# Transposing the halves of q and k and the remainders of the probabilities by fp32r products with an fp32r identity

## What was changed

The transposes of jobs "q", "k", "qk" and "rem" become ordinary matmuls in fp32r, with the data as the stationary operand and an fp32r identity as the moving one. The identity is made as fp32r from a zeroed scratch tile, and its bits serve as the fp32 identity for the transposes that stay. The last tile of q and k loads the last 128 rows of the head instead of the last 64, so that its rows 64 to 127 are the wanted ones; the clearing of the unused half of that tile goes, and the copies behind job "qk" read other columns. `qk_raw` becomes a tile of its own name on the same addresses as `qk_nat`.

```diff
-    ident, _ = place("ident", [P, P], F32)
+    ident_r, _ = place("ident", [P, P], F32R)
+    ident = ident_r[:, :].bitcast(F32)
...
-    qk_raw = qk_nat[:, :, :, :].bitcast(F32)
+    qk_raw, _ = place("qk_raw", [P, 2, NT, 2 * D], F32, at[0] - 2 * NT * 2 * D * 4)
...
-        wait_aside(sp, (cleared, 2), *waits)
+        wait_aside(sp, (cleared, 1), *waits)
...
-            sp.dma_start(qk_raw[0:REM, n, FULL, D:2 * D], head[FULL * P:S]).then_inc(qk_landed[n], 16)
+            sp.dma_start(qk_raw[:, n, FULL, D:2 * D], head[S - P:S]).then_inc(qk_landed[n], 16)
...
-                last = nc.tensor.transpose(acc[:, t * P:(t + 1) * P], qk_nat[:, "qk".index(kind), t, :].bitcast(F32), ident[:, :])
+                last = nc.tensor.matmul(acc[:, t * P:(t + 1) * P], qk_nat[:, "qk".index(kind), t, :], ident_r[:, :], start=True, stop=True)
...
-                last = nc.tensor.transpose(acc[:, n * P:(n + 1) * P], qk_nat[:, n, FULL, :].bitcast(F32), ident[:, :])
+                last = nc.tensor.matmul(acc[:, n * P:(n + 1) * P], qk_nat[:, n, FULL, :], ident_r[:, :], start=True, stop=True)
...
-                last = nc.tensor.transpose(acc[:, t * P:(t + 1) * P], p_rem[:, t, :].bitcast(F32), ident[:, :])
+                last = nc.tensor.matmul(acc[:, t * P:(t + 1) * P], p_rem[:, t, :], ident_r[:, :], start=True, stop=True)
...
-            nc.scalar.mul(q_st[:, odd, FULL * P:S], acc[:, 0:REM], SCALE)
-            nc.scalar.copy(k_st[:, odd, 0, FULL * P:S], acc[:, P:P + REM]).then_inc(bank_free[bank], 1)
+            nc.scalar.mul(q_st[:, odd, FULL * P:S], acc[:, P - REM:P], SCALE)
+            nc.scalar.copy(k_st[:, odd, 0, FULL * P:S], acc[:, 2 * P - REM:2 * P]).then_inc(bank_free[bank], 1)
...
-        nc.vector.memset(qk_raw[REM:P, :, FULL, :], 0.0).then_inc(cleared, 1)
...
-            nc.gpsimd.memset(ident[:, :], 0.0).then_inc(ident_made, 1)
+            nc.gpsimd.memset(pv_tmp[:, 0, 0:P], 0.0).then_inc(ident_made, 1)
...
-            nc.gpsimd.affine_select(out=ident[:, :], in_=ident[:, :], compare_op=ALU.not_equal, fill=1.0, base=0,
+            nc.gpsimd.affine_select(out=ident_r[:, :], in_=pv_tmp[:, 0, 0:P], compare_op=ALU.not_equal, fill=1.0, base=0,
```

More of the change, by code:

```diff
@@ L457, in sp_start @@
     def sp_start(sp):
-        sp.wait_ge(cleared, 2)
+        sp.wait_ge(cleared, 1)
         sp_load_qk(sp, 0)
```

## The program it belongs to

```python
scores = scale * np.matmul(q, k.transpose(0, 1, 3, 2))        # 4 x 8 heads, 576 x 64
thresh = np.max(scores, axis=-1, keepdims=True) - tau
scores = np.where(scores >= thresh, scores, -1000000000.0)
attn = np.exp(scores - np.max(scores, axis=-1, keepdims=True))
attn = attn / (np.sum(attn, axis=-1, keepdims=True) + 1e-09)
x = np.matmul(attn, v)                                        # heads joined: 2304 x 512
...
h = (x @ w1) * (x @ w2) @ w3 @ w_out                          # 512 -> 1024 -> 1024 -> 512
g = h @ w_in                                                  # 512 -> 2048
out = (g * (1.0 / (1.0 + np.exp(-g)))) @ w_out2
```

## The kernel as it stood

| | before |
|---|---|
| median of 3 runs | 1078.27 us |
| profiled execution | 1077.63 us |
| its span in the trace | 1075.8 us |
| PE busy (matmuls) | 1036.8 us, 96% |
| PEld busy (weight loads) | 980.8 us, 91% |
| DVE, ACT, POOL busy | 700.1, 598.4, 574.0 us |
| PE's share of the chain that ended last | 86% |
| mean granted TensorE clock | 0.995 |

### One profiled run, no edit

The page is one execution under the profiler, slowest core; times in us unless marked ns, Lnnn a source line. Parts: engine busy times, 40 slices in busy tenths (PEclk is TensorE's granted clock), DMA queues, the critical chain, the costliest instruction groups (busy, mean ns, idle before and its releaser), DMA issues.

```text
span 1075.8 us, 20729 instructions
## 1 busy us (share of the span) xinstructions
PE 1036.8 (96%) x6960; PEld 980.8 (91%) x6960; DVE 700.1 (65%) x1622; ACT 598.4 (56%) x1213; POOL 574.0 (53%) x844
## 2 busy tenths in 40 slices
PE   5888889999999999999999999999999999999998
PEld 4878788999999999999999999999998999889997
DVE  6777777777767777777777542546658665775542
ACT  6566666766666666667666433343455445554432
POOL 6566667756657657657566421234445443444342
PEclk9999999999999999999999999999999999999999
DMA  6324231212212131211211021242213512231201
GB/s 185 96 75 127 80 76 40 50 50 49 47 52 57 30 80 29 62 47 37 61 43 45 23 80 37 75 149 79 66 52 100 175 46 72 79 126 51 80 20 58
DMA packets 112007, 74.97 MB, mean 70 GB/s; under 512 B 64544, under 2 KB 96288, under 8 KB 111904
## 3 DMA queue, kind: packets, MB, share of 16 engines
q1 hardware_dynamic: 111904, 73.66, 24.7%
HBM read 55.05 MB, written 9.44 MB: 60 GB/s over the span
## 4 chain that ended last, share of the span: by engine, by line
PE 86%; DVE 6%; issue 3%; ACT 3%; POOL 1%; DMA 0%; SPq 0%; DVEq 0%; ACTq 0%; POOLq 0%
PE acc_ps L664 19%; PE tr_ps L731 15%; PE sc_ps L758 11%; PE acc_ps L676 9%; PE acc_ps L646 6%; PE sc_ps L593 6%; PE acc_ps L758 5%; PE tr_ps L607 5%; PE acc_ps L696 4%; PE acc_ps L622 3%; DVE prob L1066 1%; DVE neg_max L1052 1%; DVE uo_lo L1189 1%; PE acc_ps L631 1%; PE acc_ps L648 1%
## 5 line engine op out<-in xcount | busy, mean ns | idle before, releaser
L1303 POOL TENSOR_SCALAR prob<-prob,row_inv,p_add 128x576 f32<-128x576 f32 (+1 forms) x160 | 133.4, 834 | 130.6 <-DVE row_inv L1081 130.6
L1362 POOL TENSOR_TENSOR g_lo<-gate,g_hi 128x384 fp32r<-128x384 f32 x96 | 103.3, 1086 | 106.1 <-ACT g_hi L964 106.1
L664 PE MATMUL acc_ps<-x_hi,w_hi 128*128 128x288 f32 x512 | 156.2, 305 | 3.2 <-POOL x_lo L1349 3.2
L664 PE MATMUL acc_ps<-x_lo,w_hi 128*128 128x288 f32 x512 | 150.9, 295 | 0.0
L664 PE MATMUL acc_ps<-x_hi,w_lo 128*128 128x288 f32 x512 | 150.9, 295 | 0.0
L1066 DVE SCALAR_TENSOR_TENSOR prob<-sc_ps,thresh,prob 128x576 f32<-128x576 f32 (+1 forms) x160 | 129.4, 808 | 19.8 <-ACT prob L806 19.7
L958 ACT ACTIVATE gate<-h_sb 128x384 f32<-128x384 f32 x96 | 50.5, 526 | 163.1 <-DVE h_sb L1203 163.1
L1052 DVE TENSOR_REDUCE neg_max<-sc_ps 128x1 f32<-128x576 f32 (+1 forms) x160 | 119.9, 749 | 21.8 <-PE sc_ps L593 21.8
L1203 DVE TENSOR_TENSOR h_sb<-tr_ps,part_sb 128x384 f32<-128x384 f32 x96 | 53.2, 554 | 120.9 <-PE tr_ps L731 120.8
L818 ACT CAST pt_hi<-tr_ps 128x512 fp32r<-128x512 f32 (+1 forms) x160 | 87.4, 546 | 69.4 <-PE tr_ps L607 68.4
L806 ACT ACTIVATE prob<-sc_ps,neg_max 128x576 f32<-128x576 f32 (+1 forms) x160 | 119.2, 745 | 12.1 <-DVE neg_max L1052 10.3
(11 more groups left out here) (130 smaller groups left out, 2866.3 us busy)
## 6 DMA issues: line engine op xcount, KB each, us to landing
w_f<-in_moe_w_in_dram SPq DMA_DIRECT2D x48, 256.0 KB, 4.4
wo_f<-in_moe_w_out_dram SPq DMA_DIRECT2D x24, 512.0 KB, 3.7
k_st<-k_st SPq DMA_DIRECT2D x62, 144.0 KB, 2.5
u_dram<-u_sb SPq DMA_DIRECT2D x32, 144.0 KB, 1.7
out_dram<-o_sb SPq DMA_DIRECT2D x18, 256.0 KB, 2.4
qk_nat<-in_q_dram SPq DMA_DIRECT2D x32, 128.0 KB, 2.1
qk_nat<-in_k_dram SPq DMA_DIRECT2D x32, 128.0 KB, 2.4
v_raw<-in_v_dram SPq DMA_DIRECT2D x32, 128.0 KB, 2.2
```

The source lines that it names most:

```text
L664: last = nc.tensor.matmul(acc[:, 0:HALF], w[:, kt, m * P:(m + 1) * P], x[:, kt, cols], start=(kt == 0 and w is hi and x is x_hi), stop=(kt ...
L1303: nc.gpsimd.tensor_scalar(p, p, row_inv[0:m, s % 2:s % 2 + 1], p_add[0:m, :], ALU.mult, ALU.add).then_inc(normed, 1)
L1362: nc.gpsimd.tensor_tensor(g_lo[g % 2][:, quarter, :], gate[:, quarter, :], g_hi[g % 2][:, quarter, :].bitcast(F32), ALU.subtract).then_inc ...
```

## On the chip

New time over old: 1.0043, so close to no change.

The changed kernel takes 1081.92 us, the median of 9 runs (1079.98 to 1086.77), where the kernel before takes 1077.86 us (1076.6 to 1078.57, 9 runs): a ratio of 1.0043, 95% interval 1.0029 to 1.0057. It is slower by some 4 us, and its times are spread over 6.8 us where those of before lie within 2 us here (within 5.4 us in the 29 runs beside the experiments). The profiled execution is the longest of the nine, 1086.77 us with a span of 1084.9 us; where it loses is told by it, how much a usual run loses is told by the medians.

The account below looks back on a forecast made before the run. The prediction took TensorE to set the pace where the change acts: about 9 ns more on each of 448 products, 4 us, with some tenths gained at the start, gave about 1082 us, range 1058 to 1125.

Parts of the forecast that it names:

- one large term: On TensorE's chain, about 9 ns more on each of the 448 changed transposes, 4 us in all.
- the load sets the step: Changed products on TensorE: the fp32r weight load keeps the step near the 119 ns of the 256-column product; likeliest case.
- The step of the prediction that failed: Nearly all of the 4 us lies on TensorE's path, except in the first window, where other engines wait too.
- The larger load of the last tile and the dropped clearing: At the kernel's start, together worth some tenths of a us.
- The rival that the load is hidden everywhere: Changed products on TensorE: step falls to 67 ns, 19 us less before a first-window loss, about 1061 us; faster 0.37.
- The far end: Changed products on TensorE: load not hidden at all, 188 ns and streaming behind it, up to 1125 us; slower 0.50.

## Review

### Why the prediction was right, and where its sum was not

The forecast was 1082 us: the weight load of an fp32r product sets the step of a short one (the time from one matmul's start to the next's), and that costs 9 ns on each of the 448 changed transposes. The time, 1081.92 us, and the direction were met. The sum behind them was not: its one large term was too large, and the term that makes most of the loss was missing. That the two errors cancel to within 0.1 us is luck.

The main cause of the measured outcome is the granted clock in the first window, the first 180 us or so. With the products in the first window alone (132 of 448) the kernel took 1083.28 us against 1077.92 before, ratio 1.0039 (1.0023 to 1.0054), and 1.0026 (1.0015 to 1.0037) on another chip; with the products in the three later windows alone it took 1079.13 us, 1.0004 (0.9992 to 1.0017). In the profiled execution of the changed kernel the clock between 40 and 180 us is 0.94 instead of 1.00, and the first dense product of the second window starts at 183.9 us instead of 175.6. By an estimate, 0.06 of 140 us is 8.4 us of lost clock, and the start moved by 8.3.

Point by point:

- That the load sets the step fits the traces. The load of the changed products takes 191 to 192 ns where that of the transposes took 140. In the steady windows a product behind another product steps some 112 ns, start to start, and the first one behind a product of 288 columns 58 to 61 ns; a transpose stepped 109. That the first one is short because its load ran under the long product is read from these steps and was not tested alone. The Trainium skill says in "TensorE: Matmul & The Clock Gate", Part 2, Step-by-step, that the next weights can load while a matmul runs; the two steps, 58 and 112 ns, agree with that.
- The size of that term was wrong: 9 ns on each came from taking over the 119 ns step of the 256-column product. In the traces it is 5 ns: from the first dense product of the second window to the last scores of the last window, where 312 products run, it is 429.4 us instead of 427.8, in the changed kernel and with the products in the later windows alone. The runs measure it less sharply: with the products in the later windows alone the kernel took 2.2 us more than with all transposes back and the rest of the change in (1076.90 us), 7 ns on each. Four products are even 0.04 us shorter than four transposes; the matmuls behind them pay it back, 0.58 us for four scores instead of 0.53, which fits a load that 128 columns are too short to hide.
- The step of the prediction that failed is that nearly all of the cost lies on the path except in the first window, where other engines wait too, so that nothing was put down for that window but hidden steps. The sum didn't keep to it: it counted all 448, where 9 ns on the 316 outside that window would be 2.8 us, or 1081 us. And it is in the first window that most of the loss arises: TensorE waits for VectorE and for transfers in it, and at such waits the clock falls to 1.2 GHz. The 256-column products behind a wait then step 0.21 us instead of 0.119. In the kernel before, waits of the same length (0.93 and 0.94 us for the same line) leave the clock up.
- What the products change there was tested by streaming more: with 104 of the 132 products moving 256 columns, at the same load and in the same type, the clock between 40 and 180 us was 1.00 again and the kernel took 1078.32 us, ratio 1.0001 (0.9992 to 1.0010). So neither the load nor the number type as such lowers the clock. Why the transposes, at 128 columns too, keep it up stays open. Their step falls from 109 to 62 ns at 64 columns, which would fit if TensorE streamed for most of it, but that is inferred, not measured. The Trainium skill says in "TensorE: Matmul & The Clock Gate", Part 4, that the full clock doesn't engage for transposes; by that, products in their place would not have lowered the clock, and the runs show it lowered, 0.94 instead of 1.00.
- The larger load of the last tile and the dropped clearing were put at some tenths. With them alone, and all transposes back, the kernel took 1076.90 us, ratio 0.9987 (0.9978 to 0.9997): 1 us faster. Where that microsecond lies stays open.
- The rival that the load is hidden everywhere, at 67 ns and 1061 us, did not come true: only a product with a long one ahead of it steps 58 to 61 ns. The far end, a load that isn't hidden at all, was given as 1125 us; 188 ns and 53 ns of streaming on all 448 would be about 1137. It did not come true either, at steps of 112 ns.

In round numbers, as an estimate, a usual run loses some 2 us to the step in the later windows, gains 1 us from the rest of the change, and loses 3 us to the clock in the first window. The last differs from run to run: with the products in the first window alone the kernel took 1077.73 us at a mean clock of 0.997 and 1084.70 to 1085.95 us at 0.987.

### What to carry to other kernels

The price of a product that moves few columns can't be carried down from long ones by its columns: here its weight load and the matmul behind it counted too, so a group has to be followed to the next long matmul before a saving is booked. In a stage where TensorE already waits often, look at the granted clock before and after a change to its work. Where the matmuls are the same in number and order, the start of the same matmul in both traces shows in which stage the time went, and the clock of that stage whether it went into steps or into the clock. Where times spread more after a change than before, read the clock of each run first.

### What the runs showed of the hardware that was not expected

An fp32r weight load lasts 188 to 192 ns (medians) whether its matmul streams 128, 256, 288 or 512 columns, a load for an fp32 transpose about 140 ns. At 128 columns an fp32r product steps some 112 ns in a row of its kind, 58 to 61 ns right behind a product of 288 columns, and an fp32 transpose 109 ns: by the traces the two ways of transposing are within 5 ns of each other on the path. And work that a wait would have hidden can still cost time: 132 products, all in a window with slack, made the whole kernel 0.26 to 0.39% slower, and where they moved 256 columns instead of 128 the clock stayed up and the loss was gone.
